# Transposes three slots and values four slots behind the scores, scaled maximum first on GpSimd, squares by two row blocks, diagonals in halves, and a Newton inverse root

## The chip, the cores and the metric

The kernel runs on one core of one Trainium2 chip. The metric is the device time of one execution in microseconds; lower is better. The number compared is the median of several executions.

## The reference

Sliding window attention (each query sees itself and the 63 keys before it) is followed by a gated feed-forward layer with RMS normalisation, and by a second feed-forward layer with a squared ReLU. All in float32:

```
# q, k, v: (4, 8, 576, 64); window 64
scores = where(0 <= i - j < 64, q @ k.T / 8, -1e9)
attn = exp(scores - max(scores)); attn = attn / (sum(attn) + 1e-9)
x = attn @ v                       # regrouped to (2304 tokens, 512)
xn = x / sqrt(mean(x * x) + 1e-6) * rms_g
g, val = xn @ w_gate, xn @ w_val   # 512 -> 1536
x = (g * sigmoid(g) * val) @ w_out # 1536 -> 512
h = x @ w_in                       # 512 -> 2048
out = (max(h, 0) ** 2) @ w_down    # 2048 -> 512
```

## The kernel before, in words

All synchronisation is by hand: each engine has its own instruction stream with waits on semaphores, so each engine works strictly in the order in which its block is written.

**The feed-forward part** works on three pairs of token blocks (768 tokens each) per layer. Every operand is split into a high and a low float32r part, and a product is three matmuls (`three`). Units of one weight tile each are computed by a seven-product scheme; the first two units (`PLAIN = 2`) of the first pair are plain products (`plain`), issued in the last slots of attention.

**The attention part** takes the 16 head pairs' 144 query blocks of 64 rows in 18 groups of 8 blocks. A loop over slots `g` runs on each engine, and in each slot an engine works on several groups at different lags. The letters below are used from here on, with the group in brackets:

- TensorE: S(g) scores (L633, with the mask product L630), V(g-3) value product (L691), T(g-2) transposes of the probabilities (L665).
- VectorE: C(g) predicated copy that merges the two key blocks (L1224), M(g) negated maximum (L1231), R(g-1) reciprocal of the sums (L1236), X(g-2) copy of the transposed probabilities out of PSUM times a mask (L1244).
- GpSimd: A(g-1) adds 1e-9 to the sums (L522), K(g) scales the maximum (L526), Z(g-1) multiplies the probabilities by the reciprocals (L529), then an extra piece of work that differs by slot (squares L515, high and low parts of the plain weights L506, L495, L510, L501, diagonals L485).
- ScalarE: O(g-3) copies the value product to `acts` (L935), E(g) eight exponentials with their sums (L1004).

The scores have two PSUM buffers, so S(g) waits for E(g-2). E(g) waits for K(g), which stands on GpSimd behind A(g-1), which waits for E(g-1). T waits for Z and for the previous X, V waits for its X, and O waits for V.

**The normalisation of the first pair** is woven into the slots: squares on GpSimd (g = 8, 9, 11) and ScalarE (g = 11), column sums by TensorE (`first_sums`, L705, after slots 10 and 12), mean on VectorE (`mean_square`, L1176), square root on ScalarE (`root`, L964, with its table load), reciprocal on VectorE (`inverse`, L1181), diagonal matrices on GpSimd (`diagonals`, L485), their spreading by TensorE (`spread_half`, L713), multiplication on VectorE (`normalise`, L1184), and the split for the products (`x_high` L990 on ScalarE, `x_low` L1216 on VectorE).

## Time and profile before

| what | value |
|---|---|
| median of 3 runs | 883.41 us (881.37 to 884.25) |
| the profiled execution | 882.57 us |
| its span | 880.8 us |
| TensorE busy | 864.2 us (98%) |
| VectorE, ScalarE, GpSimd busy | 546.8, 468.2, 541.8 us |

The span is the part of the execution that the profiler's records cover, and the profiled execution took 1.8 us more than its span. Engines overlap, so only idle time of the engine that sets the end can be gained. Rows below are named in groups.

### The profile page before, as it was taken

How to read it: one execution, taken by the hardware profiler on the slowest of the kernel's cores; microseconds unless marked ns; L12 is line 12 of the kernel's file. 1: busy time of each engine (PE TensorE's matmuls, PEld its weight loads, DVE VectorE, ACT ScalarE, POOL GpSimd, SP SyncE). 2: the span in 40 equal slices, each digit the busy share in tenths (PEclk: the TensorE clock that was granted, in tenths of full speed). 3: DMA queues.
4: the chain of work that ended last, by engine and by line, in shares of the span. 5: the costliest groups of instructions: out<-in, count | busy, mean ns of one | idle time of the engine just before them, and what ended most of it. 6: DMA issues, size and time to landing. Idle time of an engine off the chain costs nothing.

```text
span 880.8 us, 16629 instructions
## 1 busy us (share of the span) xinstructions
PE 864.2 (98%) x6436; PEld 852.2 (97%) x6436; DVE 546.8 (62%) x617; ACT 468.2 (53%) x990; POOL 541.8 (62%) x521
## 2 busy tenths in 40 slices
PE   7898999999999999999999999999999999999998
PEld 6687999999999999999999999999999999999998
DVE  4759676558567548755557677676477674577222
ACT  5877665645565644555555455444455443554332
POOL 3746398583589665388856368563386743585332
PEclk9989999999999999999999999999999999999999
DMA  8863122222222212222222222222422222420222
GB/s 277 264 205 100 49 73 72 61 61 60 84 73 72 67 54 60 78 73 73 73 65 60 72 73 73 60 60 71 146 72 73 60 60 61 153 75 26 54 66 96
DMA packets 87007, 75.01 MB, mean 85 GB/s; under 512 B 5520, under 2 KB 70032, under 8 KB 86928
## 3 DMA queue, kind: packets, MB, share of 16 engines
q1 hardware_dynamic: 86784, 73.65, 28.1%
q8 instruction: 51, 0.84, 0.4%
q10 hardware_dynamic: 144, 0.29, 0.1%
q14 instruction: 28, 0.23, 0.1%
HBM read 69.21 MB, written 4.72 MB: 84 GB/s over the span
## 4 chain that ended last, share of the span: by engine, by line
PE 94%; DVE 3%; ACT 1%; issue 1%; POOL 1%; DVEq 0%; POOLq 0%
PE banks L732 30%; PE banks L734 30%; PE banks L733 30%; PE banks L691 1%; PE banks L633 1%; ACT probs L1004 1%; DVE probsT L1244 1%; PE banks L705 1%; DVE acts L1184 0%; PE banks L665 0%; DVE banks L1224 0%; PE banks L641 0%; DVE neg_max L1231 0%; PE banks L713 0%; PE banks L697 0%
## 5 line engine op out<-in xcount | busy, mean ns | idle before, releaser
L732 PE MATMUL banks<-xc_hi,w_hi 128*128 128x384 f32 x844 | 282.7, 335 | 0.2 <-DVE xc_lo L1216 0.2
L734 PE MATMUL banks<-xc_hi,w_lo 128*128 128x384 f32 x844 | 281.9, 334 | 0.0
L733 PE MATMUL banks<-xc_lo,w_hi 128*128 128x384 f32 x844 | 281.9, 334 | 0.0
L584 POOL TENSOR_TENSOR d_lo<-d_raw,d_hi 128x512 fp32r<-128x512 f32 x84 | 127.3, 1516 | 174.8 <-ACT d_hi L935 174.8
L732 PE MATMUL banks<-hs_hi,d_hi 128*128 128x384 f32 x672 | 225.1, 335 | 0.1
L734 PE MATMUL banks<-hs_hi,d_lo 128*128 128x384 f32 x672 | 224.5, 334 | 0.0
L733 PE MATMUL banks<-hs_lo,d_hi 128*128 128x384 f32 x672 | 224.5, 334 | 0.0
L1322 DVE TENSOR_TENSOR hs_lo<-h,hs_hi 128x768 fp32r<-128x768 f32 x84 | 86.4, 1028 | 137.4 <-ACT hs_hi L935 137.2
L732 PEld LDWEIGHTS banks<-xc_hi,w_hi 128*128 128x128 f32 x844 | 158.5, 188 | 0.6 <-DVE xc_lo L1216 0.4
L733 PEld LDWEIGHTS banks<-xc_lo,w_hi 128*128 128x128 f32 x844 | 158.5, 188 | 0.0
L734 PEld LDWEIGHTS banks<-xc_hi,w_lo 128*128 128x128 f32 x844 | 158.4, 188 | 0.0
L935 ACT ACTIVATE hs_hi<-h 128x768 fp32r<-128x768 f32 x84 | 70.8, 843 | 139.0 <-PE banks L734 139.0
L1161 DVE TENSOR_TENSOR w_lo<-w_raw,w_hi 128x1024 fp32r<-128x1024 f32 x58 | 79.7, 1374 | 81.9 <-ACT w_hi L935 81.9
L732 PEld LDWEIGHTS banks<-hs_hi,d_hi 128*128 128x128 f32 x672 | 126.1, 188 | 1.4 <-issue 0.7
L733 PEld LDWEIGHTS banks<-hs_lo,d_hi 128*128 128x128 f32 x672 | 126.2, 188 | 0.0
L734 PEld LDWEIGHTS banks<-hs_hi,d_lo 128*128 128x128 f32 x672 | 126.2, 188 | 0.0
L935 ACT ACTIVATE w_hi<-w_raw 128x1024 fp32r<-128x1024 f32 x116 | 109.3, 942 | 0.0
L466 POOL TENSOR_TENSOR w_raw<-w_raw 128x256 f32<-128x256 f32 x58 | 62.9, 1084 | 40.1 <-DMA w_raw<-in_w_val 21.9
L1170 DVE TENSOR_TENSOR w_lo<-w_raw,w_hi 128x768 fp32r<-128x768 f32 x58 | 71.9, 1240 | 0.1
L577 POOL TENSOR_TENSOR h<-sbb,vb 128x384 f32<-128x384 f32 x34 | 55.8, 1643 | 24.7 <-ACT sbb L1044 24.5
L1050 ACT ACTIVATE sa<-ga 128x384 f32<-128x384 f32 x58 | 30.5, 526 | 66.2 <-DVE ga L1343 66.0
L935 ACT ACTIVATE c_t<-banks 128x384 f32<-128x384 f32 x58 | 28.5, 492 | 65.0 <-PE banks L734 65.0
(93 smaller groups left out, 1074.5 us busy)
## 6 DMA issues: line engine op xcount, KB each, us to landing
d_raw<-in_w_down SPq DMA_DIRECT2D x48, 256.0 KB, 2.6
w_raw<-in_w_gate SPq DMA_DIRECT2D x36, 256.0 KB, 2.9
w_raw<-in_w_val SPq DMA_DIRECT2D x72, 128.0 KB, 2.8
d_raw<-in_w_out SPq DMA_DIRECT2D x36, 256.0 KB, 2.6
v_sb<-in_v_rows SPq DMA_DIRECT2D x16, 384.0 KB, 5.0
w_raw<-in_w_in SPq DMA_DIRECT2D x24, 256.0 KB, 2.7
w_raw<-in_w_in SPq DMA_DIRECT2D x48, 128.0 KB, 2.7
q_sb<-in_qT SPq DMA_DIRECT2D x16, 288.0 KB, 4.7
```

The source lines that it names most:

```text
L466: nc.gpsimd.tensor_tensor(raw_part(u, RAW_S3), raw_part(u, RAW_A11), raw_part(u, RAW_A21), ALU.subtract).then_inc(s_add, 1)
L577: nc.gpsimd.tensor_tensor(h_half(n, 1), sbuf_b[:], vb[:], ALU.mult).then_inc(hb_done, 1)
L584: nc.gpsimd.tensor_tensor(d_lo[m % 2][:], d_raw[m % 2][:], d_hi[m % 2][:].bitcast(F32), ALU.subtract).then_inc(dlo_done, 1)
L633: mm = pe.matmul(to, q_sb[par][r, b * WIN:(b + 1) * WIN], both, start=b > 0, stop=True)
L732: pe.matmul(ps, w_h, v_h, start=first, stop=False, skip_group_check=joined)
L733: pe.matmul(ps, w_h, v_l, start=False, stop=False, skip_group_check=joined)
L734: return pe.matmul(ps, w_l, v_h, start=False, stop=last, skip_group_check=joined)
L935: nc.scalar.activation(to, of, ACT.Copy).then_inc(done, 1)
L1050: nc.scalar.activation(sa[:], ga[:], ACT.Silu if first_layer(r) else ACT.Relu).then_inc(act_a_done, 1)
L1161: nc.vector.tensor_tensor(w_lo[u % 2][:, to], w_raw[u % 2][:, of], w_hi[u % 2][:, to].bitcast(F32), ALU.subtract).then_inc(lo1_done, 1)
L1170: nc.vector.tensor_tensor(w_lo[u % 2][:, to], w_raw[u % 2][:, of], w_hi[u % 2][:, to].bitcast(F32), ALU.subtract).then_inc(lo2_done, 1)
L1322: nc.vector.tensor_tensor(hs_lo[m % 2][:], h_chunk(r, m - M0[r]), hs_hi[m % 2][:].bitcast(F32), ALU.subtract).then_inc(hlo_done, 1)
```

## The change

The lags become T_LAG = 3, PV_LAG = O_LAG = 4, so there are 22 slots in place of 21. In each slot TensorE does S, T, V in place of S, V, T; VectorE does X before R; GpSimd does K before A and Z; ScalarE does four exponentials, the copies O, and the other four. The squares of the first pair are made by two row blocks at a time, and two of the four blocks are added before TensorE sums them, so `first_sums` has 6 matmuls in place of 12. The root and its reciprocal become one inverse root on VectorE: a guess from the bit pattern and two Newton steps, for every pair. The first diagonals are made in two halves. The plain weights are loaded and split later, and the warm-up is 9 matmuls on `ones`, which GpSimd sets first.

```diff
-N_LAG, T_LAG, PV_LAG, O_LAG = 1, 2, 3, 3
+N_LAG, T_LAG, PV_LAG, O_LAG = 1, 3, 4, 4
-WARM = 6
+WARM = 9
+ROOT_SEED = float(0x5F1FFFF9)
+ROOT_STEPS = ((-0.703952253, 0.703952253 * 2.38924456), (-0.5, 1.5))
+STEPS = 1 + 3 * len(ROOT_STEPS)
...
# SyncE
-                if i in (1, 3):
-                    load_w((i - 1) // 2)
-                if i in (9, 10):
-                    load_d(i - 9)
+                if i in (4, 6):
+                    load_w((i - 4) // 2)
+                if i in (10, 11):
+                    load_d(i - 10)
...
# GpSimd
+            nc.gpsimd.memset(ones[:], 1.0).then_inc(ones_set, 1)
...
+            def first_diagonals(c):
+                n = TB // 2
+                pool.wait_ge(rinv_done, STEPS)
+                pool.wait_ge(ms_mm, 1)
+                nc.gpsimd.tensor_tensor(diag[0][:, c * NT:(c + 1) * NT].rearrange("p (n c) -> p n c", n=n),
+                                        ident[:].unsqueeze(1).broadcast_to([P, n, P]),
+                                        guess[:, c * n:(c + 1) * n].unsqueeze(2).broadcast_to([P, n, P]),
+                                        ALU.mult).then_inc(diag_done, 1)
...
+            def square_two(kh, c):
+                of = x_block(0, kh, c)
+                nc.gpsimd.tensor_tensor(sq_all[:, 2 * kh:2 * kh + 2, c * NT:(c + 1) * NT], of, of,
+                                        ALU.mult).then_inc(sq_pool, 1)
...
             for g in range(TAIL):
                 n = g - N_LAG
+                if g < GROUPS:
+                    peak = neg_max[:, g % PR, :]
+                    pool.wait_ge(maxed, g + 1)
+                    nc.gpsimd.tensor_scalar(peak, peak, SCALE, None, ALU.mult).then_inc(biased, 1)
+                if g == 15:
+                    first_diagonals(0)
...
-                if g == 5:
+                if g == 8:
                     high1_plain(0)
-                if g == 6:
+                if g in (9, 10):
+                    pool.wait_ge(o_out, O_DONE[A_GROUP + 1])
+                    square_two(g - 9, 0)
+                if g == 11:
+                    pool.wait_ge(sq_pool, 2)
+                    nc.gpsimd.tensor_tensor(sq_all[:, 0:2, 0:NT], sq_all[:, 0:2, 0:NT], sq_all[:, 2:4, 0:NT],
+                                            ALU.add).then_inc(sq_added, 1)
+                if g == 12:
+                    pool.wait_ge(o_out, O_DONE[B_GROUP + 1])
+                    square_two(0, 1)
+                if g == 13:
                     low1_plain(0)
-                if g == 7:
+                if g == 14:
                     high2_plain(0)
                     low2_plain(0)
...
+                if g == 15:
+                    first_diagonals(1)
+                if g == 16:
                     high1_plain(1)
                     high2_plain(1)
...
-                if g == 14:
+                if g == 17:
                     low1_plain(1)
-                if g == 15:
+                if g == 18:
                     low2_plain(1)
...
# TensorE
+                if g == 14:
+                    pe.wait_ge(sq_added, 2)
+                    first_sums(1, bank[5])
+                if 0 <= g - PV_LAG < GROUPS:
+                    value_product(g - PV_LAG)
...
+                if g == 12:
+                    pe.wait_ge(sq_added, 1)
                     first_sums(0, bank[5])
...
+                if g == 15:
                     spread_half(0, bank[5])
...
# ScalarE
+                if g < GROUPS:
+                    act.wait_ge(biased, g + 1)
+                    if g >= PR:
+                        act.wait_ge(tr_done, g - PR + 1)
+                    for u in range(UNITS):
+                        exponential(g, u)
                 if 0 <= g - O_LAG < GROUPS:
...
+                    for u in range(UNITS, GU):
+                        mm = exponential(g, u)
                     mm.then_inc(exp_done, 1)
...
# VectorE
+            def inverse_root(q):
+                done = STEPS * q
+                dve.wait_ge(ms_done, q + 1)
+                nc.vector.tensor_scalar(guess[:].bitcast(I32), rms[:].bitcast(I32), -0.5, ROOT_SEED, ALU.mult,
+                                        ALU.add).then_inc(rinv_done, 1)
+                for n, (by, plus) in enumerate(ROOT_STEPS):
+                    dve.wait_ge(rinv_done, done + 1 + 3 * n)
+                    nc.vector.tensor_tensor(resid[:], guess[:], guess[:], ALU.mult).then_inc(rinv_done, 1)
+                    dve.wait_ge(rinv_done, done + 2 + 3 * n)
+                    nc.vector.scalar_tensor_tensor(out=resid[:], in0=resid[:], scalar=by, in1=rms[:], op0=ALU.mult,
+                                                   op1=ALU.mult).then_inc(rinv_done, 1)
+                    dve.wait_ge(rinv_done, done + 3 + 3 * n)
+                    nc.vector.scalar_tensor_tensor(out=guess[:], in0=resid[:], scalar=plus, in1=guess[:], op0=ALU.add,
+                                                   op1=ALU.mult).then_inc(rinv_done, 1)
...
+                if g == 13:
+                    dve.wait_ge(sq_pool, 3)
+                    dve.wait_ge(sq_done, 1)
+                    nc.vector.tensor_tensor(sq_all[:, 0:2, NT:PW], sq_all[:, 0:2, NT:PW], sq_all[:, 2:4, NT:PW],
+                                            ALU.add).then_inc(sq_added, 1)
+                if g == 14:
                     mean_square(0, bank[5])
+                    inverse_root(0)
```

The part of the normalisation that follows (spread, normalise, high and low parts, plain products) keeps its order and stands one slot later on each engine; V(g-4) and `first_sums(1)` of slot 14 stand behind T(g-3), as above.

GpSimd before, slots 9 and 10 (one line each for A, K, Z and the extra squares):

```order
L522 TENSOR_SCALAR sums<-sums 128x8
L526 TENSOR_SCALAR neg_max<-neg_max 128x8
L529 TENSOR_TENSOR probs_108<-probs_108,sums 128x512
L515 TENSOR_TENSOR sq_2_87<-acts 128x384
L515 TENSOR_TENSOR sq_3_88<-acts 128x384
L522 TENSOR_SCALAR sums<-sums 128x8
L526 TENSOR_SCALAR neg_max<-neg_max 128x8
L529 TENSOR_TENSOR probs_109<-probs_109,sums 128x512
L506 CAST w_hi_54<-w_raw_58 128x768
L510 CAST w_hi_54<-w_raw_58 128x256
```

GpSimd after, slots 10 to 12:

```order
L540 TENSOR_SCALAR neg_max<-neg_max 128x8
L546 TENSOR_SCALAR sums<-sums 128x8
L548 TENSOR_TENSOR probs_108<-probs_108,sums 128x512
L532 TENSOR_TENSOR sq_all<-acts 128x2x384
L540 TENSOR_SCALAR neg_max<-neg_max 128x8
L546 TENSOR_SCALAR sums<-sums 128x8
L548 TENSOR_TENSOR probs_109<-probs_109,sums 128x512
L557 TENSOR_TENSOR sq_all<-sq_all 128x2x384
L540 TENSOR_SCALAR neg_max<-neg_max 128x8
L546 TENSOR_SCALAR sums<-sums 128x8
L548 TENSOR_TENSOR probs_110<-probs_110,sums 128x512
L532 TENSOR_TENSOR sq_all<-acts 128x2x384
```

K has moved ahead of A, and so directly behind the extra work of the slot before; the extra work of slot 11 is now an addition, and there are four slots with such work in a row and the larger `low1_plain` in the fifth.

VectorE before, slots 12 and 13 (the mean behind slot 12, the reciprocal of the root behind slot 13):

```order
L1244 TENSOR_TENSOR probsT_102<-banks,mask_t 128x1024
L1176 TENSOR_SCALAR rms<-banks 128x6
L1224 COPY_PREDICATED banks<-pick,banks 128x8x64
L1231 TENSOR_REDUCE neg_max<-banks 128x8
L1236 RECIPROCAL sums<-sums 128x8
L1244 TENSOR_TENSOR probsT_103<-banks,mask_t 128x1024
L1181 RECIPROCAL rms<-rms 128x6
L1224 COPY_PREDICATED banks<-pick,banks 128x8x64
```

VectorE after, the end of slot 14:

```order
L1263 TENSOR_TENSOR probsT_102<-banks,mask_t 128x1024
L1271 RECIPROCAL sums<-sums 128x8
L1189 TENSOR_SCALAR rms<-banks 128x6
L1195 TENSOR_SCALAR guess<-rms 128x6
L1199 TENSOR_TENSOR resid<-guess 128x6
L1201 SCALAR_TENSOR_TENSOR resid<-resid,rms 128x6
L1204 SCALAR_TENSOR_TENSOR guess<-resid,guess 128x6
L1199 TENSOR_TENSOR resid<-guess 128x6
L1201 SCALAR_TENSOR_TENSOR resid<-resid,rms 128x6
L1204 SCALAR_TENSOR_TENSOR guess<-resid,guess 128x6
L1248 COPY_PREDICATED banks<-pick,banks 128x8x64
```

Two small operations in two slots have become eight in one, ahead of the next slot's predicated copy.

## Rows read from the trace of the kernel before

**Rows 1.** Four stretches by windows: PE, PEld, DVE, ACT, POOL busy, PEclk, DMA, GB/s.

```profile
0.00:80.00 80.00, 66.63 (x1715) 57.17 (x1715) 50.59 (x81) 58.87 (x321) 42.73 (x85) 0.94 0.73 233
80.00:880.80 800.80, 797.58 (x4724) 795.06 (x4722) 496.21 (x537) 409.29 (x671) 499.07 (x436) 1.00 0.24 70
24.90:28.30 3.40, 3.40 (x76) 2.95 (x79) 1.98 (x4) 1.52 (x9) 1.86 (x4) 0.52 1.06 330
55.50:62.30 6.80, 6.80 (x119) 6.33 (x122) 2.09 (x5) 3.73 (x11) 1.50 (x3) 0.50 0.55 186
```

**Rows 2.** Timeline of GpSimd: start, length, line, operation, idle before.

```profile
8.63 0.24 POOL L526 TENSOR_SCALAR neg_max<-neg_max 128x8 f32<-128x8 f32 x1 [4.03 <-DVE neg_max L1231]
...
40.87 0.24 POOL L522 TENSOR_SCALAR sums<-sums 128x8 f32<-128x8 f32 x1
41.19 0.24 POOL L526 TENSOR_SCALAR neg_max<-neg_max 128x8 f32<-128x8 f32 x1
41.43 1.06 POOL L529 TENSOR_TENSOR probs<-probs,sums 128x512 f32<-128x512 f32 x1
42.45 1.61 POOL L515 TENSOR_TENSOR sq<-acts 128x384 f32<-128x384 f32 x2
...
65.69 0.24 POOL L526 TENSOR_SCALAR neg_max<-neg_max 128x8 f32<-128x8 f32 x1
...
66.94 1.82 POOL L495 TENSOR_TENSOR w_lo<-w_raw,w_hi 128x768 fp32r<-128x768 f32 x1
...
77.72 0.24 POOL L526 TENSOR_SCALAR neg_max<-neg_max 128x8 f32<-128x8 f32 x1 [1.54 <-DVE neg_max L1231]
```

**Rows 3.** Timeline of VectorE: group 9, the mean, two normalise, a low part.

```profile
39.26 0.69 DVE L1224 COPY_PREDICATED banks<-pick,banks 128x512 f32<-128x512 uint16 x1
40.05 0.69 DVE L1231 TENSOR_REDUCE neg_max<-banks 128x8 f32<-128x512 f32 x1
...
41.27 1.18 DVE L1244 TENSOR_TENSOR probsT<-banks,mask_t 128x1024 f32<-128x1024 f32 x1
...
57.16 0.17 DVE L1176 TENSOR_SCALAR rms<-banks 128x6 f32<-128x6 f32 x1 [2.77 <-PE banks L705]
...
78.76 1.13 DVE L1184 SCALAR_TENSOR_TENSOR acts<-acts,gain,banks 128x384 f32<-128x384 f32 x2
79.80 0.95 DVE L1216 TENSOR_TENSOR xc_lo<-acts,xc_hi 128x768 fp32r<-128x768 f32 x1
```

**Rows 4.** Timeline of ScalarE: first and last record of E(9), then copies.

```profile
41.46 0.31 ACT L1004 ACTIVATE probs<-banks,neg_max 128x64 f32<-128x64 f32 x1 [0.18 <-POOL neg_max L526]
...
43.70 0.24 ACT L1004 ACTIVATION_READ_ACCUMULATOR probs<-banks,neg_max 128x1 f32 x1
44.04 0.66 ACT L935 ACTIVATE acts<-banks 128x448 f32<-128x448 f32 x2
```

**Rows 5.** Timeline of TensorE: warm-up, two gaps, one full slot, sums.

```profile
1.98 2.93 PE L641 MATMUL banks<-ident 128*128 128x128 f32 x12 [1.98 <-POOL ident_bf L440]
...
24.62 0.27 PE L633 MATMUL banks<-k_sb,q_sb 64*64 64x128 f32 x1 [1.74 <-issue]
...
34.11 0.33 PE L691 MATMUL banks<-probsT,v_sb 64*64 64x64 f32 x4 [0.80 <-issue]
...
38.03 1.10 PE L633 MATMUL banks<-k_sb,q_sb 64*64 64x128 f32 x32
39.40 1.15 PE L691 MATMUL banks<-probsT,v_sb 64*64 64x64 f32 x60 [0.27 <-DVE probsT L1244]
40.48 0.66 PE L665 MATMUL banks<-ident,probs 128*128 128x128 f32 x4
...
53.60 3.52 PE L705 MATMUL banks<-ones,sq 128*128 128x1 f32 x24 [0.78 <-ACT sq L956]
```

**Rows 6.** Timeline of TensorE at the end of attention.

```profile
78.89 1.15 PE L691 MATMUL banks<-probsT,v_sb 64*64 64x64 f32 x60 [1.66 <-DVE probsT L1244]
...
80.81 0.44 PE L732 MATMUL banks<-xc_hi,w_hi 128*128 128x384 f32 x1 [0.18 <-DVE xc_lo L1216]
```

More of the change, by code:

```diff
@@ L30 @@
 BF16 = mybir.dt.bfloat16
+I32 = mybir.dt.int32
 ALU = mybir.AluOpType
@@ L457, in _ @@
                                             channel_multiplier=-sign).then_inc(consts, 1)
-            pool.wait_ge(consts, step)
-            nc.gpsimd.memset(ones[:], 1.0).then_inc(consts, 1)
             pool.wait_ge(consts, CONSTS)
@@ L638, in slot @@
                     if g == 0:
+                        pe.wait_ge(ones_set, 1)
+                        for n in range(WARM):
+                            pe.matmul(bank[5][:, 0:P], ones[:], ones[:], start=True, stop=True)
                         pe.wait_ge(consts, 6)
-                        for n in range(WARM):
-                            pe.matmul(bank[5][:, 0:P], ident[:], ident[:], start=True, stop=True)
                         pe.wait_ge(first_in, 32)
@@ L703, in first_sums @@
                 for n in range(c * TB // 2, (c + 1) * TB // 2):
-                    for k in range(KT):
+                    for k in range(2):
                         mm = pe.matmul(ps[:, n:n + 1], squares[0][k][:, n * P:(n + 1) * P], ones[:, 0:1],
-                                       start=k == 0, stop=k == KT - 1)
+                                       start=k == 0, stop=k == 1)
                 if c == 1:
@@ L1009, in _ @@
                     act.wait_ge(o_out, O_DONE[B_GROUP + 1])
-                    square_half(2, 1)
-                    square_half(3, 1)
-                if g == 12:
-                    root(0)
-                if g in (15, 16):
-                    x_high(0, ("B11", "B21")[g - 15], KT)
-                if g in (17, 18):
-                    x_high(0, ("B12", "B22")[g - 17], 2 * KT)
-                if g == 19:
+                    nc.scalar.activation(sq_all[:, 2:4, NT:PW], x_block(0, 1, 1), ACT.Square).then_inc(sq_done, 1)
+                if g in (16, 17):
+                    x_high(0, ("B11", "B21")[g - 16], KT)
+                if g in (18, 19):
+                    x_high(0, ("B12", "B22")[g - 18], 2 * KT)
+                if g == 20:
                     gate_plain(0, 0)
-                if g == 20:
+                if g == 21:
                     x_high(0, "T3")
@@ L1111, in _ @@
                             square(r + 1, s - 2)
-                        if s == 8:
-                            root(r + 1)
                         if s == 11:
@@ L1336, in _ @@
                         mean_square(r + 1, v_banks(r)[0])
-                    if s == 9 and r + 1 < PAIRS:
-                        inverse(r + 1)
+                        inverse_root(r + 1)
                     dve.wait_ge(p2_done, n)
```

116 lines of the change are left out of this document (38 added, 78 removed).

## The prediction

> **What bounds the kernel now.** I read the windows first. From 80 us to the end TensorE is busy for 797.6 of 800.8 us at granted clock 1.00; before 80 us it is busy for 66.6 of 80 [rows 1]. The chain of waits agrees: behind 81 us it is one matmul after another. So the feed-forward part is bound by TensorE's work, which this change leaves alone, and only the first 81 us can move. There the time goes in three ways: short waits, two stretches at the half level of the clock (granted clock 0.52 and 0.50, the 1.2 GHz level, over 3.4 and 6.8 us), each behind a gap or one-column matmuls on TensorE, and gaps in the middle of a group of matmuls that no semaphore explains (1.74 and 0.80 us before single instructions) [rows 1, 5].
>
> Next I read the timelines of the four engines for one slot without special work. TensorE needs 1.10 for S and, start to start, 1.08 for V and 0.58 for T: 2.76 us, and waits 0.27 for X [rows 5]. ScalarE needs 2.48 for E(9) (41.46 to 43.94) and about 0.58 for O [rows 4]. The maximum M(9) is done at 40.74, but K(9) starts at 41.19, since it stands behind A(8) at 40.87, which waited for E(8) [rows 2, 3]. I use K(g) as the clock of the slots: K(0) 8.63, K(9) 41.19, K(14) 65.69, K(17) 77.72 [rows 2].
>
> **The change, stretch by stretch.** *Start.* Six warm-up matmuls take 2.93 us [rows 5], so nine take 4.4; they start about 1.0 (the `ones` are set first) and end at 5.4, where the scores' inputs are there at 4.8. Up to 0.6 lost, nothing if the clock rises sooner; I take +0.4.
>
> *K(0) to K(9).* With K ahead of A and T and V a slot later, what ties the slots is the pair of score buffers. From the end of E(g-2): S 1.10, 0.13 to C, 0.79 to M, M 0.69, K 0.15 later, 0.27 to E, E itself 2.48, and 0.14 to the next S (an estimate: the size of the other handovers, 0.13 and 0.15): 5.75 us for two slots, 2.87 each, in slots 0 to 3; with O in the middle of E, (5.75 + 0.58) / 2 = 3.16 from slot 4 on [rows 2 to 5]. That is 4 x 2.87 + 5 x 3.16 = 27.3 against 32.56 in the trace: -5.3. A slot of 3.16 leaves 0.4 free on TensorE and about 1 us on GpSimd. The plain weights' work is moved out of these slots.
>
> *K(9) to K(14).* Here GpSimd binds. K .32, A .32, Z 1.02 and squares 1.61, start to start [rows 2], and a wait for R of 0.25 (no row; a small operation of about 0.2 with its handover) make 3.5; I take 3.6, since K(g+1) now stands behind all of it. Slot 9 is the first and loses only what exceeds its room: 3.8. The addition of slot 11 has no row; between the squares (1.61) and `w_lo` (1.82), so 3.6 to 3.8: 3.7. Slot 13 with `w_lo`: 3.8. Sum 3.8 + 3.6 + 3.7 + 3.6 + 3.8 = 18.5 against 24.5: -6.0. The gain is not in the steady slots but in what goes: `first_sums` with 24 records took 3.52 us after a wait of 0.78 [rows 5] and has half the records now (half the time, beside GpSimd's cycle, so hidden; if that cover were gone, 1.3 to 1.8 each), ScalarE's root with its two table loads goes, and so does, I think, the half clock that followed. The new waits of TensorE on the added squares have queued behind them S(13) after slot 12, and V(10) and S(15) in slot 14; the first addition is made a slot earlier, the second ends about 0.9 before E(13) does, so neither is last. The added `Square` on ScalarE (two copies of 512 columns in all took 0.66 [rows 4], so about 0.9 for 768) stands in a slot that GpSimd binds; without that cover it costs 0.9.
>
> *K(14) to K(17).* The eight small operations on VectorE each wait for the one before. None has such a chain before; the nearest row is the mean with 0.17 us [rows 3], and dependent pairs start 0.03 to 0.10 after each other's end (C to M [rows 3]), so 0.20 to 0.29 each, 1.6 to 2.3 in all; I take 1.8. Counted from K(14): R(13) is done at 0.6, the mean at 0.8, the chain at about 2.5, and C(15), M(15) and the handover end at 4.0, which is K(15). Counted from K(15): K ends at 0.3, the first half diagonal (384 columns, as one of the two squares of 1.61 [rows 2], so 0.8) at 1.1; TensorE, done with V(11) at -0.9, waits these 2 us, spreads it (three matmuls with float32 operands, about 0.8) and starts S(16), which is queued behind, at 1.95; S, C and M with their handovers take 2.85: K(16) at 4.8. Slot 16, VectorE with two `normalise` (1.13 [rows 3]): 3.9. Sum 12.7 against 12.0: +0.7.
>
> *Tail.* Before, TensorE is continuous from 80.81, 3.1 after K(17) [rows 2, 6]. After, VectorE does from M(17) on: X, R, `x_low`, two `normalise`, X(15), R, two `normalise`, `x_low(B21)`, with 1.14, 0.1, 0.95 and 1.05 [rows 3] 1.1 + 0.1 + 0.95 + 1.05 + 1.1 + 0.1 + 1.05 + 0.95 = 6.4, to which some 0.2 of gaps come. TensorE waits for X(15) (0.7) and for `x_low(B21)` (0.5) and is continuous at K(17) + 6.6, with the same work left as at 80.81 (three half products, then V and T in between): +3.5. This is the price of one slot more. The weight sums that follow on GpSimd are 2.1 later, less than TensorE, and stay hidden.
>
> *Later pairs.* In step 8 of the first two pairs VectorE gets 1.6 more ahead of the addition that frees a bank, and ScalarE loses its tables. VectorE is idle for 305 of 801 us there and TensorE for 3, so no wait of TensorE on VectorE is there to be lengthened [rows 1]. I take nothing; with no cover at all it would be 1.6 twice, and I give that little weight.
>
> *Loads.* The plain weights' loads (two times 512 KB) move from the second and fourth head pair to the fifth and seventh. Their first user, GpSimd in slot 8, is two slots behind. The loads of v wait for V, so they and what is queued behind them on SyncE, the next k, come up to a slot later, with three slots in hand. Nothing; if a load came too late, its slot would grow by the lateness.
>
> The sum is +0.4 - 5.3 - 6.0 + 0.7 + 3.5 = -6.7. It supposes that nothing unexplained comes back. The two gaps are no semaphore's; I take them for late instruction fetches beside full DMA queues, which the trace does not prove. I let 1.5 of 2.5 us come back. One stretch of half clock for the two of before, most likely behind the 2 us wait of slot 15: 0.9. Net -4.3. The profiled execution was 882.57, its span 880.8 and 1.8 around it, so 878.3; the median of the runs shown is 0.84 above the profiled one, so **879.1** for a median.
>
> **The rivals.** *All of it* (0.15): no gap and no half clock comes back. -6.7: 876.7, and 875 if slots 9 to 13 are at 3.5. For it: the early loads are lighter. Against: one of the two gaps lies beside normal loads.
>
> *The gain is eaten* (0.18): in slots 9 to 13 Z waits for R, which now stands behind X (1.14), in each slot and not only in the first; then the cycle is 4.0, +2.0, and the gaps (2.5) and half clock (0.9) come back in full: -6.7 + 2.0 + 2.5 + 0.9 = -1.3, 882.1. Against: VectorE is done with X while GpSimd is still at the extra work.
>
> *The clock decides, slower* (0.07): in slots 9 to 16 TensorE is busy for 2.76 of some 3.7 us. If the half level held through all eight, a slot would be 2 x 2.76 = 5.5 in place of 3.75: +14, less the 0.9 counted, 892. It decides (slower than before by 0.3%) from 7 / 1.75 = 4 such slots. For it: two half-clock stretches stand in the trace before [rows 1]. Against: S(9) starts at 38.03 and T(7) ends at 41.14, so the slot had its full 1.10 for S, that is the full clock, with 0.27 of waiting in 3.05 [rows 5].
> The Trainium skill, page "TensorE: Matmul & The Clock Gate", section "A second HAM failure mode: psum-queue depth-cycling", says that short idle times of TensorE between groups of matmuls, with PSUM buffers in turn, can make the clock swing between its two levels. By that rule this rival would be the likely one; the trace bears it out in two places and not in that slot.
>
> **How the numbers follow.** The forecast (0.60) is 876.5 to 881.5, from the bounds above (start 0.6, addition and chain 1.0, gaps 0 to 2.5, clock 0 to 1.8). With 0.15 below and 0.18 above, 875.0 to 883.0 leaves out the slow rival and the edges. A measurement of this kernel tells 0.3%, 2.65 us, from no change: faster is below 880.8. Faster: 0.55 + 0.15 = 0.70. Same: 0.05 + 0.16 = 0.21. Slower: 0.02 + 0.07 = 0.09.
>
> **What would show it.** K(9) near 36 and K(14) near 55; steady K to K of 3.1 to 3.2; in slots 9 to 13 K directly behind the extra work, at 3.5 to 3.8; eight small operations in 1.6 to 2.3; K(17) near 68 to 70; TensorE without waits from K(17) + 6 to 7, at 75 to 78. Wrong would be: gaps above 1 us as often as before, a granted clock of 0.50 for more than 7 us, or waits of TensorE behind 90 us.

## The result, and the profile after

The changed kernel takes 889.0 us (median of five runs, 886.54 to 892.81) against 883.41 before: ratio 1.0076, 95% interval [1.0044, 1.0109]. That is slower, outside the forecast range, and on the side to which I had given 0.09. The profiled execution is the lowest of the five: 886.54 us, its span 884.8.

The windows of the kernel after first: the stretch K(0) to K(9), and the two stretches of [rows 1] (columns as there).

```profile
7.83:39.67 31.84, 24.18 (x673) 20.06 (x666) 20.55 (x33) 24.62 (x153) 13.24 (x26) 0.84 0.81 273
0.00:80.00 80.00, 61.91 (x1644) 52.62 (x1648) 52.36 (x86) 55.85 (x319) 45.19 (x84) 0.91 0.70 226
80.00:884.80 804.80, 798.69 (x4778) 795.69 (x4778) 502.58 (x551) 403.37 (x661) 501.78 (x436) 1.00 0.24 71
```

Before 80 us TensorE is busy for 4.7 us less than in [rows 1], and behind 80 us it now also stands still for 6.1 us in place of 3.2. The front has hardly become shorter, and the end has become worse. The timeline of GpSimd gives the clock of the slots (K is L540, A L546, Z L548, the first diagonals L493), as [rows 2] did before.

```profile
7.83 0.25 POOL L540 TENSOR_SCALAR neg_max<-neg_max 128x8 f32<-128x8 f32 x1 [3.34 <-DVE neg_max L1254]
...
39.67 0.24 POOL L540 TENSOR_SCALAR neg_max<-neg_max 128x8 f32<-128x8 f32 x1
...
49.81 1.06 POOL L548 TENSOR_TENSOR probs<-probs,sums 128x512 f32<-128x512 f32 x1 [0.68 <-DVE sums L1271]
50.83 1.81 POOL L557 TENSOR_TENSOR sq_all<-sq_all 128x768 f32<-128x768 f32 x1
...
61.52 0.23 POOL L540 TENSOR_SCALAR neg_max<-neg_max 128x8 f32<-128x8 f32 x1
...
66.53 0.24 POOL L540 TENSOR_SCALAR neg_max<-neg_max 128x8 f32<-128x8 f32 x1 [1.91 <-DVE neg_max L1254]
66.74 0.83 POOL L493 TENSOR_TENSOR sq_all<-ident,guess 128x384 f32<-128x384 f32 x1
...
74.92 0.24 POOL L540 TENSOR_SCALAR neg_max<-neg_max 128x8 f32<-128x8 f32 x1 [0.24 <-DVE neg_max L1254]
```

K(0) to K(9) takes 31.84 us (32.56 before), K(9) to K(14) 21.85 (24.5), K(14) to K(17) 13.4 (12.0). So by K(17) the kernel after is 2.8 us ahead. It loses that, and the 4.0 us by which its span is longer, behind that point. The timeline of TensorE shows both the missing gain (first two rows) and the loss (the last three).

```profile
30.34 0.34 PE L654 MATMUL banks<-k_sb,q_sb 64*64 64x128 f32 x4 [2.58 <-issue]
...
45.42 0.36 PE L654 MATMUL banks<-k_sb,q_sb 64*64 64x128 f32 x4 [1.74 <-issue]
...
67.62 0.60 PE L738 MATMUL banks<-sq_all,ones 128*128 128x128 f32 x3 [2.60 <-POOL sq_all L493]
...
82.17 0.45 PE L757 MATMUL banks<-xc_hi,w_hi 128*128 128x384 f32 x1 [1.11 <-DVE xc_lo L1240]
...
154.32 0.44 PE L757 MATMUL banks<-xc_hi,w_hi 128*128 128x384 f32 x1 [0.95 <-DVE va L1377]
```

TensorE runs without waits only from 82.17 (80.81 in [rows 6]), and the waits of TensorE behind 95 us, of which the kernel before shows none, are these (us in total, times, longest):

```profile
PE banks L757 <- DVE va L1377: 1.9, 2, 1.0
```

The span is 4.0 longer: 1.36 by the later start of the continuous work, 1.9 by the two waits, and 0.7 because the same 4718 matmuls behind that point are busy for 797.63 us in place of 796.95, which I did not follow further. The medians differ by 5.6 us, 1.6 more than these two profiles. In the profile of the repeat e5 below the span is 5.6 longer (886.4), by the same three terms: 3.05 us of later start, 1.9 of waits and 0.6 of busy time.

Behind "issue" there is no semaphore. The gaps of this kind above 0.5 us sum to 5.1 us between K(0) and K(14), against 3.2 before. Each ends a little behind a packet of 16 KB on the queue q8, "instruction": the packet of 27.84 to 28.74 us is followed by the end of a gap at 30.34, that of 42.34 to 44.0 by 45.42; before, 22.13 to 23.15 by 24.62, and 31.74 to 32.68 by 34.11 [rows 5].

The rows of VectorE show the Newton chain in step 8 of the second pair (from L1195 to the last L1204), with the mean ahead of it and, behind it, the additions that free the banks: ga L1369, and va L1377, which TensorE waits for until 154.32.

```profile
149.78 0.16 DVE L1189 TENSOR_SCALAR rms<-banks 128x6 f32<-128x6 f32 x1
149.97 0.79 DVE L1195 TENSOR_SCALAR guess<-rms 128x6 int32<-128x6 int32 x1
150.79 0.65 DVE L1199 TENSOR_TENSOR resid<-guess 128x6 f32<-128x6 f32 x1
151.48 0.17 DVE L1201 SCALAR_TENSOR_TENSOR resid<-resid,rms 128x6 f32<-128x6 f32 x1
151.68 0.59 DVE L1204 SCALAR_TENSOR_TENSOR guess<-resid,guess 128x6 f32<-128x6 f32 x1
...
152.50 0.59 DVE L1201 SCALAR_TENSOR_TENSOR resid<-resid,rms 128x6 f32<-128x6 f32 x1
153.13 0.17 DVE L1204 SCALAR_TENSOR_TENSOR guess<-resid,guess 128x6 f32<-128x6 f32 x1
153.24 0.56 DVE L1369 TENSOR_TENSOR ga<-banks,c_t 128x384 f32<-128x384 f32 x1
153.71 0.55 DVE L1377 TENSOR_TENSOR va<-banks,c_u 128x384 f32<-128x384 f32 x1
```

From 149.97 to 153.24 the chain takes 3.3 us. Operations on 128x6 elements that take 0.17 us at one place take 0.59 to 0.79 at another. The timeline of GpSimd at the same time:

```profile
149.05 1.67 POOL L598 TENSOR_TENSOR h<-sbb,vb 128x384 f32<-128x384 f32 x1 [1.92 <-ACT sbb L1059]
150.69 0.73 POOL L477 TENSOR_TENSOR w_raw<-w_raw 128x256 f32<-128x256 f32 x1
151.50 0.75 POOL L481 TENSOR_TENSOR w_raw<-w_raw 128x256 f32<-128x256 f32 x1
152.32 0.75 POOL L485 TENSOR_TENSOR w_raw<-w_raw 128x256 f32<-128x256 f32 x1
```

Each long operation of VectorE ends where one of GpSimd does: L1195 at 150.76 (GpSimd's at 150.72), L1199 at 151.44 (151.42), L1204 at 152.27 (152.25), L1201 at 153.09 (153.07). Those of 0.17 us start where GpSimd has just ended; L1189, which reads its input from PSUM, takes 0.16 us in the middle of GpSimd's operation of 1.67. The Trainium skill, page "SBUF — State Buffer", section "Who interferes with whom", has the two engines share a pair of ports under an exclusive lock that is held for a whole instruction, taken by a VectorE operation in a two-port mode or with two SBUF inputs; by that rule a small operation beside a longer one of GpSimd lasts until that one ends, and the trace agrees here four times.

### The profile page after: what moved, and what is told of

The parts are those of the page before. It is cut to its first block, busy times and chain, and to the rows that moved or that the text cites. A ratio compares the mean times of both kernels' runs of the same rounds, so it can differ in the third digit from the quotient of the medians.

```text
span 884.8 us, 16602 instructions
## 1 busy us (share of the span) xinstructions
PE 860.6 (97%) x6418; PEld 848.3 (96%) x6418; DVE 554.9 (63%) x636; ACT 459.2 (52%) x980; POOL 547.0 (62%) x520
## 4 chain that ended last, share of the span: by engine, by line
PE 92%; DVE 3%; issue 2%; POOL 2%; ACT 1%; DVEq 0%; POOLq 0%; ACTq 0%
PE banks L757 29%; PE banks L759 29%; PE banks L758 29%; PE banks L654 2%; PE banks L716 1%; POOL probs L548 1%; DVE probsT L1263 1%; ACT probs L975 1%; DVE banks L1248 1%; PE banks L685 0%; PE banks L662 0%; PE banks L738 0%; POOL w_lo L512 0%; DVE acts L1208 0%; PE banks L722 0%
```

## The experiments

All ratios are to the kernel before on the same chip. "Gaps" are TensorE's gaps ended by "issue" above 0.5 us; times between K's come from each run's one profile. A float32 matmul of the kernel is two records of the trace, each with its weight load; a transpose or a mask product is one. "Records" below are these.

### The root and the loads

**e1_root_late**: the kernel after, with the root of pairs 2 and 3 on ScalarE again.

```
+                        if s == 8:
+                            root(r + 1)          # ScalarE
...
-                        inverse_root(r + 1)
+                    if s == 9 and r + 1 < PAIRS:
+                        inverse(r + 1)           # VectorE
```

> The kernel after, but the second and third pair take the root as before (square root on ScalarE in step 8, reciprocal on VectorE in step 9); only the first pair has the Newton steps. Theory A (the eight small operations are 3.5 us in the steps of the feed-forward part, not 1.8, because several of them last 0.6 to 0.9 us beside a GpSimd operation, and VectorE is then too late for the next product): both waits of TensorE of 0.95 us behind step 8 go, 1.9 us faster than the kernel after. Rival B (those waits are only where some other lateness shows): no change, within 0.5 us.

886.07 us, ratio 1.0034 [1.0019, 1.0048]. No wait of TensorE behind 95 us is left, and the time is 2.5 us or more below that of the kernel after (1.0076, and 1.0062 when it was run again); what it gains beyond the 1.9 of the waits is not explained.

**e2_before_newton**: the kernel before, with the Newton chain for all three pairs in place of the root and the reciprocal.

> The kernel before with nothing but the inverse root by Newton steps for all pairs, in the place of mean, square root and reciprocal. Theory A: TensorE gets two waits near 0.95 us in the feed-forward part, +1.9 us; in attention the two table loads (2.6 us on ScalarE) go and some 3 us of small operations come on VectorE, between -1.5 and +1; in all 0.4 to 3 us slower than before. Rival B: no waits in the feed-forward part, 0 to 1.5 us faster than before.

884.46 us, 1.0019 [1.0007, 1.0032]. The waits of TensorE behind 95 us appear here too, in the same size:

```profile
PE banks L738 <- DVE va L1357: 1.9, 2, 1.0
```

Put in, the chain brings the two waits of 1.9 us; taken out, it takes them away. The 1.7 us of time here are no price for the later pairs alone, since this run changes the first pair too (K(9) to K(14) is 25.60 in place of 24.5).

**e3_after_light** and **e4_before_light**: the loads of v from the fifth head pair on bring 128 columns only, so the output lacks what the rest would give; e3 is the kernel after, e4 the kernel before.

```
-                sp.dma_start(v_sb[n][:].rearrange("p m c -> p (m c)"), v_rows[bass.ds(i * P, P), :])
+                cols = HELD * P if i < VR else P
+                sp.dma_start(v_sb[n][:]...[:, 0:cols], v_rows[bass.ds(i * P, P), 0:cols])
```

> The kernel after, with the loads of v from the fifth head pair on cut from 768 to 128 columns (the other columns keep older values, so part of the values is left out of the computation); no wait is changed. Theory C (the gaps in the middle of matmul groups, 7.6 us in the profile after and 3.2 before, are late instruction fetches behind full DMA queues, and they bring the half clock): gaps in attention sink to below 3 us, the granted clock keeps 1.00 from slot 5 on, 4 to 7 us faster than the kernel after. Rival D (the gaps hang on the engines' order, not on the loads): gaps as before, within 1 us of the kernel after.

> The kernel before, with the same cut of the loads of v from the fifth head pair on (part of the values is left out of the computation). Theory C: its gaps (3.2 us) and the first half clock stretch (1.8 us lost) largely go, 2 to 4 us faster than before, less than the cut gives the kernel after. Rival D: within 1 us of before.

e3: 887.55 us, 1.0048 [1.0032, 1.0065]; e4: 881.16 us, 0.9983 [0.997, 0.9996]. e4 gains 1.5 us, just clear of the noise; e3 is 1.2 to 2.5 us below the kernel after, and its interval overlaps that kernel's. Theory C had 4 to 7 and 2 to 4. Gaps get fewer, and large ones stay: 4.1 us in e3 (2.03, 0.75 and 1.33) against 5.1 and 7.3 in two profiles of the kernel after, and one of 2.19 in e4 against 3.2. The load on the queues lengthens attention a little (K(0) to K(9) is 30.06 in e3); taking part of it away does not end the gaps.

### The lags, the squares, the order of K and A

**e5_after_again**: the kernel after, unchanged.

> The kernel after once more, unchanged, so that it is timed on the same chip as the three kernels beside it. Expected 1.003 to 1.009 of before; its profile shows how far gaps and half clock in attention move from one execution to the next.

887.92 us, 1.0062 [1.0047, 1.0076]; K(0) to K(9) 32.10, gaps 7.3 us between K(0) and K(14), continuous at K(17) + 7.26. The loss repeats.

**e6_lags_back**: the kernel after with the lags of before and all special work one slot earlier.

```
-N_LAG, T_LAG, PV_LAG, O_LAG = 1, 3, 4, 4
+N_LAG, T_LAG, PV_LAG, O_LAG = 1, 2, 3, 3
```

> The kernel after with the lags of before (transposes two slots, values and copies three behind, 21 slots) and all work of the normalisation, the plain weights and the plain products one slot earlier again; orders in a slot, squares, diagonals, Newton steps and warm-up stay as after. Theory E (the extra slot costs more in the tail than the looser waits give): TensorE is continuous 2 to 3.5 us after K(17) less late than in the kernel after, 1.5 to 4 us faster than it. Rival F (the looser waits are what keeps the slots at 3.2): K(0) to K(9) grows by 2 to 4 us and the kernel is equal to after or slower.

885.68 us, 1.0024 [1.0012, 1.0036]: the ratio falls by 0.0038, 3.4 us (2.2 by the medians). K(0) to K(9) is 31.48 in its profile, so the tighter lags cost the slots nothing there. At the end of attention TensorE is continuous 2.2 us behind K(17) = 77.26, 5.0 us less than in the kernel after, where I had expected 2 to 3.5 less:

```profile
79.48 0.66 PE L685 MATMUL banks<-ident,probs 128*128 128x128 f32 x4 [0.93 <-POOL probs L548]
```

**e7_squares_back**: the kernel after with single squares, no additions, and 12 matmuls for each half of the token sums.

```
-                    for k in range(2):
+                    for k in range(KT):
                         mm = pe.matmul(ps[:, n:n + 1], squares[0][k][:, n * P:(n + 1) * P], ones[:, 0:1],
```

> The kernel after with the squares of before: single row blocks, no additions, 12 matmuls in each column sum. My step (the halved sums are worth little, being beside GpSimd's cycle): within 1 us of the kernel after; each sum 1.3 to 2 us longer. Rival G (the halved sums are the main gain between K(9) and K(14)): 2 to 4 us slower than the kernel after. Rival H (the additions of slots 11 and 13 cost more than they save): 0.5 to 1.5 us faster.

889.72 us, 1.007 [1.0048, 1.0092]. The intervals overlap that of the kernel after, so the added squares are worth 0 to 2 us and this run says no more. Its profile is that of its slowest execution (893.41): the slot of `first_sums` takes 11.8 us, with the clock at the half level for 13.7. In slot 13 it settles one thing, see K(9) to K(14) below.

**e8_k_first**: the kernel before, with only K put ahead of A on GpSimd.

> The kernel before with one change: on GpSimd the scaling of the maximum K(g) stands before the addition A(g-1). My step: a slot without special work goes from 3.05 to 3.28 down by 0 to 0.2, the first slots by 0.3 to 0.6, in all 1 to 2.5 us faster than before. Rival I (the room it makes on ScalarE is lost to the waits of TensorE for X and to fetch gaps): within 0.8 us of before.

885.73 us, 1.0029 [1.0018, 1.0041]: 2.6 us slower, from a step that was to gain in every slot. Its timelines of VectorE and of TensorE in slot 15 show how:

```profile
70.12 0.20 DVE L1236 RECIPROCAL sums<-sums 128x8 f32<-128x8 f32 x1 [0.67 <-POOL sums L526]
70.24 1.18 DVE L1244 TENSOR_TENSOR probsT<-banks,mask_t 128x1024 f32<-128x1024 f32 x1
```

```profile
71.48 1.15 PE L691 MATMUL banks<-probsT,v_sb 64*64 64x64 f32 x60 [1.58 <-DVE probsT L1244]
```

A now comes behind K, R waits for A, X stands behind R on VectorE, and V on TensorE waits for X: 1.58, 0.99 and 2.51 us in slots 15 to 17, where the kernel before waits 0.80, 0.20 and 1.66.

**e12_k_first_x_first**: e8, with X ahead of R on VectorE as well.

> The kernel before with K ahead of A on GpSimd, and X ahead of R on VectorE. K ahead of A alone gave 1.0029, with X standing behind R, which waited 0.67 us for A in slots 15 to 17. Theory (the loss came from X behind a late R): with X ahead of R the 2.6 us vanish, 0.999 to 1.001, TensorE's waits in slots 15 to 17 back near 0.80, 0.20, 1.66. Rival (Z comes later by as much as R does, and V and T wait for it all the same): 1.002 to 1.004.

885.81 us, 1.0035 [1.0021, 1.0048]. The theory missed the time: the loss stays. It was right about its place only: K(14) to K(17) is 12.01 again (14.20 in e8, 12.03 before), and V waits 0.22, 0.22 and 0.95 for X. But K(0) to K(14) is 60.70 here and 57.06 in the kernel before, with gaps of 4.2 us against 3.2. The rival had the number right and the reason wrong. Why K first costs on this kernel even so is not settled by one profile.

**e11_sum_first**: the kernel after with only A ahead of K again.

> The kernel after with A ahead of K on GpSimd again, nothing else. The prediction's premise (A ahead of K holds E(g) behind E(g-1) and costs about 0.3 us a slot) gives K(0) to K(9) longer by 2 to 3 us and a ratio of 1.009 or more. The rival (K does not stand on the path that ends the slots, X and the fetch gaps do) gives a ratio within 0.15 per cent of the kernel after, 1.005 to 1.008, and K(0) to K(9) at 31 to 33 us.

889.11 us, 1.0074 [1.0061, 1.0088]: equal to the kernel after. From slot 4 on, slots without a gap of 0.5 us or a half clock take 3.65 to 3.72 us here, and 2.63 and 3.03 in the kernel after, which has only two of them before K(9) (3.3 in e10). So K ahead of A does shorten such a slot as the prediction had it; yet the time is the same. (K(0) to K(9) is 33.86, one gap of 2.86 in it; I had expected 31 to 33.)

**e9_best_of_both**: e6 with e1's root, and with A ahead of K and R ahead of X. **e10_lags_and_root**: e6 with e1's root alone, so K first and X ahead of R.

> The kernel after, with the lags 1, 2, 3, 3 and all special work one slot earlier, the root of pairs 2 and 3 on ScalarE, A ahead of K on GpSimd and R ahead of X on VectorE as before the change. What is left of the change: the squares by two row blocks and their additions, the half diagonals, the Newton chain for the first pair, the plain weights' work elsewhere, the exponentials in two parts, the longer warm-up. Theory (the loss is one extra slot, the chain in the later pairs, and nothing else of size): waits of TensorE behind 95 us gone, TensorE continuous within 3.5 us of K(17), ratio to the kernel before 0.998 to 1.001, with K(9) to K(14) in 22 to 23 us in place of 24.5. Rival (the new squares and halves themselves cost, by fetch gaps of TensorE in other places): 1.002 or more.

> As the run with the lags back (ratio 1.0024), and the root of pairs 2 and 3 on ScalarE again. Theory (the two waits of 0.95 us behind 140 us are the chain's): 1.9 us less than that run, ratio 1.000 to 1.001, no wait of TensorE above 0.3 us behind 95 us. If K ahead of A costs here what it cost in the kernel before (2.6 us), this run stands 1 to 3 us above the one with both orders back; if R behind X shields it, the two are equal within 1 us.

e9: 883.03 us, 1.0005 [0.9992, 1.0017]; e10: 882.85 us, 0.9998 [0.9989, 1.0008]. Both equal the kernel before, and neither beats it. Neither has a wait of TensorE on another engine behind 95 us. With the lags and the root of the later pairs back the loss is gone: 1.0062, 1.0024 (lags), 0.9998 (lags and root). e9's slots are steady at 3.71 from slot 4 on with gaps of 0.6 us in sum up to K(9), e10's are 3.3 between gaps of 4.6 us; the two take the same time.

### The supply of instructions

What was left is why next to nothing of the 5.3 us between K(0) and K(9) comes (0.7, and 0.5 in e5). In the kernel after, the packets of the instruction queue that start at 21.73 and 53.5 us have six intervals between them for 7.6 slots by the K's: one packet for 1.27 slots. A slot of TensorE has 98 records (60 for V, 34 for S, 4 for T), each with a weight load. The Trainium skill, page "Advanced Engine Details and Errata", section "ISA Cache", gives a cache line of 16 KB, 256 instructions; by that rule the 196 instructions of a slot would ask for a packet each 1.31 slots, and the trace agrees. So do the pages of the whole execution: the kernel after and, below it, e13, the run with fewer instructions that follows.

```profile
PE 860.6 (97%) x6418; PEld 848.3 (96%) x6418; DVE 554.9 (63%) x636; ACT 459.2 (52%) x980; POOL 547.0 (62%) x520
q8 instruction: 51, 0.84, 0.4%
...
PE 853.7 (97%) x5906; PEld 841.0 (96%) x5906; DVE 556.0 (63%) x636; ACT 459.1 (52%) x980; POOL 547.5 (62%) x520
q8 instruction: 47, 0.77, 0.4%
```

With 1024 records of matmuls and weight loads less, this queue has 4 packets less: 256 for each, and the queue is TensorE's.

**e13_fewer_instructions** (kernel after), **e17_fewer_again** (the same once more, so its output lacks the same part) and **e15_before_fewer** (kernel before):

```
-                            if own or b > 0:
+                            if own:
```

The second half of the value product goes: 28 of its 60 records in most groups, 14 matmuls of the kernel. Those that are left each start and end their own sum.

> The kernel after without the value product's second half (the matmuls on the block before: 28 of 60 in most groups), so the output lacks that block's part; TensorE has about 56 instructions of some 200 less in each slot, and V is about half as long. Theory (TensorE's instruction supply sets the pace of the attention slots: one packet of 16 KB for about 1.3 slots, and slots of 3.2 us ask for the next one too soon): packets come at 1.8 slots or more, the unexplained gaps above 0.5 us between K(0) and K(14) sum to less than 2 us in place of 5.1 to 7.3, K(0) to K(9) is 27 to 29.5 us, and the ratio falls from 1.006 to 1.002 or less. Rival (the gaps come from the load on the DMA queues or belong to places of the program, not to the count): gaps of 4 us or more, K(0) to K(9) above 30.5.

> The run with fewer instructions once more, beside the one above on the same chip: ratio 1.000 to 1.002, K(0) to K(9) 27 to 29, gaps above 0.5 us between K(0) and K(9) under 1.5 us if what its one profile showed is a property of the kernel; 30.5 or more if it was that execution's luck.

> The kernel before without the same 28 matmuls of the value product. Theory of the supply: the three gaps (3.2 us) shrink below 1.5, and since K stands behind A here the slots stay at 3.1 to 3.4 and K(0) to K(9) comes to 28.5 to 30.5; the gain on the kernel before is 2 to 4 us (ratio 0.9955 to 0.998), smaller than what the same edit gains on the kernel after (4 to 6 us), whose slots could be shorter. Rival: both gain the same.

e13: 883.71 us, 1.0006 [0.9995, 1.0018]; e17: 883.77 us, 1.0007 [0.9995, 1.0019]; e15: 879.25 us, 0.9952 [0.9939, 0.9966]. In e13 K(0) and K(9) stand at

```profile
8.21 0.25 POOL L540 TENSOR_SCALAR neg_max<-neg_max 128x8 f32<-128x8 f32 x1 [3.71 <-DVE neg_max L1254]
...
35.73 0.24 POOL L540 TENSOR_SCALAR neg_max<-neg_max 128x8 f32<-128x8 f32 x1
```

so 27.52 us (27.50 in e17) against 31.84 and 32.10 with all instructions, and 27.3 in the forecast. The gaps there sum to 0.6, and a packet comes for 1.74 slots (22.02 to 53.09 us, five intervals for 8.7 slots; I had expected 1.8 or more); 98 records to 70 is nearly the same proportion. The DMA rows count the packets of the instruction queue from K(0) to K(14), in e13 and then in the kernel after (packets, MB, share of 16 engines):

```profile
q8 instruction: 7, 0.11, 0.9%
```

```profile
q8 instruction: 9, 0.15, 1.1%
```

The clock does not explain it. Its mean over K(0) to K(9) is 0.88 in e13 and 0.84 in the kernel after, but e1, which differs from the kernel after only behind attention, has 0.89 in its profile and still takes 31.07 us with gaps of 3.55 (e13 first, then e1):

```profile
8.21:35.73 27.52, 20.43 (x514) 16.30 (x506) 20.36 (x33) 24.40 (x153) 13.28 (x27) 0.88 0.90 308
8.09:39.16 31.07, 22.53 (x659) 18.39 (x652) 20.39 (x33) 24.59 (x153) 13.27 (x26) 0.89 0.82 277
```

The same cut gives the kernel before 3.9 us and the kernel after 4.2 (against e5, on the same chip) to 5.3 (against the first result). I had expected it to gain less on the kernel before; these numbers do not tell the two apart.

**e14_one_column**, meant as the control:

```
+                                    w = WIN if own else 1        # columns of the matmul
```

> The control: the kernel after with the same matmuls on the block before kept, but one column wide in place of 64, so the output lacks nearly the same part, the work of V is as small as in the run with fewer instructions, and the count of instructions is that of the kernel after. Theory of the supply: gaps above 0.5 us of 4.5 us or more between K(0) and K(14), K(0) to K(9) 30.5 to 32.5, ratio 1.004 to 1.008. If TensorE's work in V is what matters, it equals the run with fewer instructions within 1 us.

891.57 us, 1.0088 [1.0068, 1.0108], K(0) to K(9) 32.84 with gaps of 3.2; both the ratio and the stretch lie a little above what I had expected. Full count, full loss. But it is no control for the time: the value product takes as long with one column in nearly half of its matmuls as with whole ones (1.04 us for 56 records here and in the kernel after). So it has neither less work nor fewer instructions.

```profile
26.86 1.04 PE L718 MATMUL banks<-probsT,v_sb 64*64 64x64 f32 x56
...
30.89 0.69 PE L654 MATMUL banks<-k_sb,q_sb 64*64 64x128 f32 x5 [2.21 <-issue]
```

**e16_fewer_same_work**: e13, and the time given back to TensorE in three matmuls of 128 columns. They are six records, so a slot has 76 in place of 98 (the "3 instructions in place of 28" of the expectation counts matmuls against records: it is 3 matmuls for 14, or 6 records for 28).

```
+                if 4 <= g < 12:
+                    for k in range(3):
+                        pe.matmul(bank[5][:, 0:P], ones[:], ones[:], start=True, stop=True)
```

> The kernel after without the 28 matmuls of the value product on the block before, and in slots 4 to 11 three matmuls of 128 columns into a bank that is idle there, whose result nobody reads: with some 0.17 us each (four transposes of that size take 0.66) they give TensorE back the 0.5 us that the 28 took, with 3 instructions in place of 28. Theory of the supply: the unexplained gaps above 0.5 us between K(0) and K(9) stay under 1.5 us in sum (3.4 and 3.9 in the kernel after), K(0) to K(9) is 27.5 to 30, and the ratio 1.001 to 1.003. Rival (TensorE's time in the slot, not the count, makes the slots lose what the run with fewer instructions gained): K(0) to K(9) 31 or more, ratio 1.004 or more.

883.91 us, 1.0004 [0.9989, 1.002], K(0) to K(9) 27.94, no gap above 0.5 us up to K(9). The three matmuls hold TensorE for 0.83 us in each of these slots, more than the 28 records had (1.15 for 60, 0.69 for 32), and cost 0.4 us up to K(9) and nothing that the time shows:

```profile
31.26 0.63 PE L685 MATMUL banks<-ident,probs 128*128 128x128 f32 x4
31.72 0.83 PE L690 MATMUL banks<-ones 128*128 128x128 f32 x6
32.49 0.69 PE L719 MATMUL banks<-probsT,v_sb 64*64 64x64 f32 x32
...
39.58 0.40 PE L719 MATMUL banks<-probsT,v_sb 64*64 64x64 f32 x12 [3.26 <-issue]
```

So the count and not TensorE's time makes the gaps up to K(9). The last row, a gap of 3.26 us just behind K(9), shows that a smaller count makes them fewer and does not end them.

## Why the prediction was wrong, step by step

The sum gave -6.7 us and with what I let come back -4.3; the span grew by 4.0. Term by term, forecast, then the profile (the kernel after repeated as e5 in brackets where it differs much):

| term | forecast | measured | off by |
|---|---|---|---|
| start, K(0) | +0.4 | -0.8 (-0.5) | -1.2 |
| K(0) to K(9) | 27.3 | 31.84 (32.10) | +4.5 |
| K(9) to K(14) | 18.5 | 21.85 (22.50) | +3.3 |
| K(14) to K(17) | 12.7 | 13.4 (13.83) | +0.7 |
| K(17) to continuous | 6.6 | 7.25 (7.26) | +0.65 |
| later pairs | 0 | +1.9 | +1.9 |
| rest of the feed-forward part | 0 | +0.7 | +0.7 |

**The step that failed is K(0) to K(9), by the way its gaps were treated.** The sum of the slots (2.87, then 3.16 us: 27.3) holds to 0.25 us where gaps are nearly absent, in e13 and e17. In part that is luck: the first four slots take 12.2 us in both where I had 11.5, the next five 15.3 where I had 15.8. I had called the gaps "late instruction fetches", priced them as a fixed 2.5 us of which 1.5 would come back (a third gap of 0.68 stood in the same trace, 3.2 in all), and computed the slots as if their pace had nothing to do with them. The runs show that TensorE's instruction supply is a resource of these slots like the pair of score buffers: with 28 records fewer in a slot they reach the pace that the other engines allow, with TensorE's time given back in six records they do too, and with the full count K(0) to K(9) takes 31.1 to 34.9 us in the kernels made from this one with whole loads (30.1 in e3), whether K or A comes first (e9 against e10, e11 against e5). e9 shows the other side: where the order alone holds a slot at 3.71 us, gaps of only 0.6 us are left at the full count. The kernel before was held by it as well: e15 takes K(0) to K(9) in 29.41 in place of 32.56. That the gaps are waits for instructions is the reading that fits all of this; no record shows the wait itself. What the runs do not show either is how the fetch is triggered, or why a gap is 0.6 us at one place and 3.3 at another.

**The extra slot was priced nearly right, and bought nothing.** I gave the tail +3.5 (K(17) + 6.6 against + 3.1); it was +4.2, and with the lags back the ratio falls by 3.4 us in e6. The looser lags were to pay for it with the waits for X. Those waits went but for some 0.2 us in single slots, and the slots did not get shorter (31.84 and 32.10 with them, 31.48 in e6).

**"Later pairs: I take nothing" was the wrong bound of the two that stood there.** I had argued from sums: VectorE idle for 305 of 801 us, so cover is there. It is not there in step 8, where the additions that free the banks for TensorE stand right behind the chain. The chain of "1.6 twice" took 3.3 us in the second pair, and in two pairs it cost two waits of 0.95. Without it the ratio falls by 0.0028 or more (e1) and by 0.0026 (e10 against e6), 2.3 us and more. The mean idle time of an engine says nothing of the one place where it is waited for.

**The chain's length was mis-sized.** 1.6 to 2.3 us was the bound, 1.8 the value; slot 14 has 2.6 from the first operation (62.37) to C(15) (64.96), and the waits of TensorE and GpSimd behind it grew with it: 2.60 us before the first half diagonal's matmuls, where I had 2. Single operations took 0.59 to 0.91 us in place of 0.20 to 0.29, each beside an operation of GpSimd. The bound had been worked out from small operations that had GpSimd idle or stood elsewhere; which operations of GpSimd would lie beside the chain was not asked.

**K(9) to K(14): the mechanism was right, sizes were not.** GpSimd binds there as I said, and the addition took 1.81, the upper bound. Z waits for R for 0.32 to 0.68 us where I had 0.25, since A, R and Z are a chain across two engines in each slot; with few instructions these slots still take 20.51 (e13; 21.86 in e17 with a gap of 1.48), 2 and more above the forecast. And the second addition of squares, which I put on VectorE in slot 13 at no price, stands beside Z there:

```profile
57.95 0.91 DVE L1275 TENSOR_TENSOR sq_all<-sq_all 128x768 f32<-128x768 f32 x1
```

```profile
58.12 1.66 POOL L548 TENSOR_TENSOR probs<-probs,sums 128x512 f32<-128x512 f32 x1 [0.68 <-DVE sums L1271]
```

Z takes 1.66 us beside it, in e13 and e6 too, and 1.06 in e7, which has no such addition: 0.6 us in the chain of GpSimd, in a slot of 4.63 where I had 3.8. That the rest of this stretch is the gap of 1.74 and what the half level of the clock holds up was not tried. This term did gain, 2.65 of the 6.0.

**The start.** K(0) came 0.8 us earlier in place of 0.4 later: the first scores start 0.1 later (4.98 against 4.86) and take 1.10 us in place of 2.00, so the clock was up by then, the case that I had named and not taken.

**K first.** The premise that a slot gains by K ahead of A is right for the slot (2.6 to 3.3 against 3.7) and wrong for the kernel: on the kernel before it loses 2.6 us (e8), on the kernel after it changes nothing (e11).

**The rivals.** None was the one that came. "The gain is eaten" came nearest: Z did wait for R (0.32 to 0.68 us), and the gaps came back; it stopped at 882.1 because it kept the forecast for K(0) to K(9) and for the later pairs. "The clock decides" did not: the half level stood for 13.6 us in three stretches (10.2 in two before, where the matmuls of the first 14.5 us, which no clock record covers, also last as at the half level), and e13 reached its 27.52 us with a mean of 0.88. It named the right side for a reason that the runs do not bear out. By the rule of the Trainium skill cited there, the page "TensorE: Matmul & The Clock Gate", section "A second HAM failure mode: psum-queue depth-cycling", the clock would have been the likely cause; no run here shows a loss of that size by it.

Of what the text named as signs that it is wrong, all three came true in the first profile: gaps above 1 us as often as before, waits behind 90 us, and the half level for more than 7 us.

## What to carry to other kernels

Before you shorten a stage that is made of many small matmuls, count its instructions for each engine: if gaps without a semaphore stand in the trace near packets of the instruction queue, the supply may be one of the stage's limits, and buffers, lags and order may only move the waits into the gaps, as here. The lever is then fewer instructions, not a better order; here that was shown by leaving work out, and no kernel with the full output and fewer instructions was run. Ask for each dependent chain of small operations which operation stands right behind it and who waits for that, place by place, since an engine's mean idle time does not tell; and count a slot more of lag as a slot more at the end, to be paid at once, against a gain that has to be shown first.

## What the hardware showed that I had not expected

- TensorE's instruction supply limits an attention slot of 98 records (196 with the weight loads): a packet of 16 KB, 256 instructions by the counts of two kernels, came for each 1.27 slots, with gaps of 0.5 to 3.3 us. Up to K(14) all but one of them in all profiles end 0.9 to 1.6 us behind the end of a packet. With 28 records fewer K(0) to K(9) fell from 31.84 to 27.52 us, and the kernel by 4.2 to 5.3 us; the kernel before by 3.9.
- A matmul of one column took as long as one of 64 columns in this form (64x64 tile, float32): 56 records took 1.04 us, whether all had 64 columns or nearly half of them had one.
- Operations of VectorE on 128x6 elements took 0.17 to 0.31 us, or 0.59 to 0.91, in the same chain; four of the long ones in the second pair end within 0.04 us of an operation of GpSimd. In the other direction Z of GpSimd took 1.66 us in place of 1.06 beside an addition on VectorE. That was read from the trace and not tried by itself.
- The half level of the clock lay at other places in each profile (24.8 and 55.5 us before; 11.5, 31.9 and 45.6 after; 12.4, 49.9 and 60.1 in e13), and K(0) to K(9) did not follow its mean.
